# Seven tiles that can be empty, moved from the end of a loop over 43 tiles to every sixth place

**Profile.** The page is one execution under the profiler, slowest core; times in us unless marked ns, Lnnn a source line. Parts: engine busy times, 40 slices in busy tenths (PEclk is TensorE's granted clock), DMA queues, the critical chain, the costliest instruction groups (busy, mean ns, idle before and its releaser), DMA issues.

```text
span 554.0 us, 12525 instructions
## 1 busy us (share of the span) xinstructions
PE 433.0 (78%) x4530; PEld 254.7 (46%) x4531; DVE 297.5 (54%) x515; ACT 221.1 (40%) x328; POOL 228.5 (41%) x145
## 2 busy tenths in 40 slices
PE   1489999996895436455669499999999999999930
PEld 0467777775553324442223244545445454545410
DVE  5888899941372642279285733443434343343472
ACT  0457777754132969484633311211112121211240
POOL 2666656630010669965500333243333424333332
PEclk9989999989587858658699989999999999999965
DMA  9897977999478998999495001111111111111110
GB/s 301 314 399 260 375 291 258 378 394 330 142 270 338 367 397 321 390 354 382 159 354 201 5 16 51 42 52 49 40 60 40 59 42 59 42 41 55 38 39 1
DMA packets 44871, 106.75 MB, mean 193 GB/s; under 512 B 4576, under 2 KB 5664, under 8 KB 44832
## 3 DMA queue, kind: packets, MB, share of 16 engines
q1 hardware_dynamic: 37904, 95.42, 46.6%
q0 software_dynamic: 4816, 10.06, 5.6%
q10 hardware_dynamic: 2112, 0.71, 0.6%
HBM read 96.25 MB, written 11.88 MB: 195 GB/s over the span
## 4 chain that ended last, share of the span: by engine, by line
PE 58%; DMA 14%; DVE 10%; issue 5%; ACT 5%; POOL 5%; SPq 1%; POOLq 0%; DVEq 0%; ACTq 0%
PE banks L1831 34%; DMA big<-in_q 5%; DMA big<-in_moe_w 5%; PE banks L1818 3%; PE banks L1431 3%; POOL big L525 2%; PE banks L1465 2%; DMA ring<-in_moe_w 2%; PE banks L1480 2%; POOL big L557 2%; PE banks L1508 2%; ACT big L721 2%; PE banks L1603 2%; PE banks L1683 2%; PE banks L1628 1%
## 5 line engine op out<-in xcount | busy, mean ns | idle before, releaser
L1831 PE MATMUL banks<-big,work 128*128 x864 | 193.4, 380 | 0.5 <-issue 0.5
L1831 PEld LDWEIGHTS banks<-big,work 128*128 128x128 f16 x864 | 83.4, 98 | 95.1 <-issue 2.5
L903 ACT ACTIVATE work<-banks 128x512 f16<-128x512 f32 x86 | 46.6, 595 | 181.7 <-PE banks L1831 163.3
L1366 DVE TENSOR_SCALAR work<-banks,tok,unscale 128x512 f32<-128x512 f32 x43 | 34.8, 810 | 124.4 <-PE banks L1831 119.0
L581 POOL DMA_INDIRECT out<-work,token_of x43 | 43.7, 1015 | 129.3 <-DVE split_ct L1348 115.2
L574 POOL DMA_INDIRECT tok<-token_rows,token_of x43 | 44.1, 1025 | 44.2 <-DVE token_of L1250 26.3
L1358 DVE SCALAR_TENSOR_TENSOR work<-banks,work 128x512 f16<-128x512 f32 x86 | 55.2, 684 | 0.3 <-ACT work L903 0.3
L525 POOL TENSOR_TENSOR big<-big 128x1152 f32<-128x1152 f32 x16 | 33.6, 2120 | 32.1 <-DVE big L963 32.1
L1431 PE MATMUL banks<-big 64*64 64x128 f32 x1152 | 38.1, 281 | 9.3 <-ACT big L607 6.0
L518 POOL TENSOR_TENSOR big<-big 128x2304 f32<-128x2304 f32 x8 | 32.4, 4054 | 25.0 <-DVE big L944 25.0
L1431 PEld LDWEIGHTS banks<-big 64*64 64x64 f32 x1152 | 33.9, 139 | 13.6 <-issue 6.5
(11 more groups left out here) (224 smaller groups left out, 655.0 us busy)
## 6 DMA issues: line engine op xcount, KB each, us to landing
ring<-in_moe_w SPq DMA_DIRECT2D x12, 2048.0 KB, 11.0
big<-in_moe_w SPq DMA_DIRECT2D x9, 2048.0 KB, 13.6
big<-in_moe_w SPq DMA_DIRECT2D x10, 1024.0 KB, 12.1
big<-in_k SPq DMA_DIRECT2D x8, 1152.0 KB, 5.8
big<-in_q SPq DMA_DIRECT2D x8, 1152.0 KB, 11.8
big<-in_v SPq DMA_DIRECT2D x8, 1152.0 KB, 9.2
kvg<-in_moe_w SPq DMA_DIRECT2D x4, 1024.0 KB, 7.3
ring<-in_moe_w SPq DMA_DIRECT2D x4, 1024.0 KB, 10.4
```

The costliest lines, as they stand in the source:

```text
L903: act.activation(h_hi[n][:, b * 512:(b + 1) * 512], psum[2 * n + b], ACT.Relu).then_inc(h_hi_ready, 1)
L1366: dve.tensor_scalar(y_out[n], psum[4 + n], srt[:, ds(t, 1), NS], unscale[:, ds(ev, 1)], ALU.mult, ALU.mult).then_inc(y_scaled, 1)
L1831: last = pe.matmul(psum[4 + n], h[n][:, j * P:(j + 1) * P], w_pair[:, ds(ev, 1), w, j, :].rearrange("p o n -> p (o n)"), start=j == 0 and ...
```

**Timings so far.**

| what | value |
|---|---|
| median of 3 runs | 549.73 us (548.12 to 550.54) |
| the profiled execution | 555.85 us, its span 554.0 us |
| TensorE matmuls | 433.0 us busy, 78% of the span |
| VectorE, ScalarE, GpSimd | 54%, 40%, 41% of the span |
| second product (L1831) | 864 matmuls, which are 24 for each of 36 tiles |
| first product (L1818) | 304 matmuls, which are 8 for each of 38 tiles |
| chain of work that ended last | TensorE 58%, of which the second product's line is 34% of the span |

**Task.**

```python
def _moe2_ref(x, w_gate, w_output_gate, w1, w2):        # N, D, E, F = 4608, 512, 8, 1024
    logits = x @ w_gate
    e_idx = np.argmax(logits, axis=1)
    ...
    for e in range(E):
        mask = e_idx == e
        ...
        h = np.maximum(x[mask] @ w1[e], 0.0)
        ye = h @ w2[e]
        out[mask] = gate_w[mask, None] * eom[mask, e, None] * ye
```

**Modification.** The 43 tiles keep their numbers, but the loop visits them in another order: the place p stands for tile `tile_at(p)`, which is five of the sure tiles and then one of the seven that can lie past the end, and so on; the last place has tile 35. A branch now stands at every sixth place, one around its first product and another around its second. The rows, their transposes and the two halves of the hidden layer have three buffers instead of two and are made earlier: on TensorE step p transposes the rows of place p+4, on VectorE step p takes those of p+5 and makes the low half of p+2. The wait for `y_scaled` stands ahead of the first product instead of between the two. The gathers count on three semaphores instead of four. The loops on TensorE and VectorE have six places in their body instead of two and four, and their first and last places are written out. The rows, transposes and outputs move to a buffer that is free by then. In the diff removed code is shown for the buffers alone; the functions of before stand above.

```diff
-        split_c = split_ct[:, :].bitcast(F16).rearrange("p (a n c) -> p a n c", a=2, n=2)
...
-        c_rows = split_c[:, 0]
-        c_stack = split_c[:, 1]
-
...
+        c_rows, c_stack = [ring_b[:, a:a + 3 * P // 2].bitcast(F16).rearrange("p (n c) -> p n c", n=3) for a in (1024, 1280)]
...
-        h_hi = [work[:, n * 512:n * 512 + 512].bitcast(F16) for n in (0, 1)]
-        h_lo = [work[:, n * 512:n * 512 + 512].bitcast(F16) for n in (2, 3)]
-        y_out = [work[:, n * 512:n * 512 + 512] for n in (4, 5)]
+        h_hi = [work[:, n * 512:n * 512 + 512].bitcast(F16) for n in (0, 1, 2)]
+        h_lo = [work[:, n * 512:n * 512 + 512].bitcast(F16) for n in (3, 4, 5)]
+        y_out = [ring_b[:, n * 512:n * 512 + 512] for n in (0, 1)]
...
-        gathered = [sem(f"gathered{n}") for n in range(4)]
+        gathered = [sem(f"gathered{n}") for n in range(3)]
...
+        def tile_at(p):
+            g, i = divmod(p, 6)
+            return NT + g if i == 5 else 5 * g + i
...
             pool.wait_ge(table_written, 16)
             pool.wait_ge(cT_copied, 3)
...
+            def gather(p):
+                t = tile_at(p)
+                if p >= 3:
+                    pool.wait_ge(c_rows_ready, p - 2)
                 pool.indirect_dma_start(
                     out=srt[:, t, :], out_offset=None, in_=table,
                     in_offset=bass.IndirectOffsetOnAxis(ap=token_of[:, t:t + 1].bitcast(U32), axis=0),
...
+                    bounds_check=N - 1, oob_is_err=False).then_inc(gathered[p % 3], 16)
+            def store(p, n):
+                t = tile_at(p)
+                pool.wait_ge(y_scaled, p + 1)
                 pool.indirect_dma_start(
                     out=out, out_offset=bass.IndirectOffsetOnAxis(ap=token_of[:, t:t + 1].bitcast(U32), axis=0),
                     in_=y_out[n], in_offset=None, bounds_check=N - 1, oob_is_err=False).then_inc(y_stored[n], 16)
...
             pool.wait_ge(token_ready, 1)
             pool.wait_ge(rows_cleared, 1)
...
+            for p in range(8):
+                gather(p)
+            for p in range(TILES):
+                store(p, p % 2)
+                if p + 8 < TILES:
+                    gather(p + 8)
...
         def _(act):
...
+            def relu(p, n, m, reused):
                 for b in (0, 1):
...
+                    act.wait_ge(h_done, 2 * p + (b + 1))
...
+                        act.wait_ge(y_done, p - 2)
+                    act.activation(h_hi[m][:, b * 512:(b + 1) * 512], psum[2 * n + b], ACT.Relu).then_inc(h_hi_ready, 1)
+            for p in (0, 1, 2):
+                relu(p, p % 2, p, False)
+            with act.Fori(0, (TILES - 7) // 6) as h:
+                for i in range(3, 9):
+                    relu(6 * h + i, i % 2, i % 3, True)
+            for p in range(TILES - 4, TILES):
+                relu(p, p % 2, p % 3, True)
...
         def _(dve):
...
             dve.wait_ge(g_split, E)
...
+            def take(p, t, m, count):
                 dve.wait_ge(gathered[m], count)
...
+                dve.tensor_copy(c_rows[:, m, :].rearrange("p (a s) -> p a s", a=2), src).then_inc(c_rows_ready, 1)
+            def turn(p, m):
+                dve.wait_ge(cs_done, p + 1)
+                dve.tensor_copy(c_stack[:, m, :], psum[7][:, 0:P // 2].bitcast(F16)).then_inc(cs_copied, 1)
+            def low(p, n, m):
                 for b in (0, 1):
...
+                    dve.wait_ge(h_hi_ready, 2 * p + (b + 1))
...
+                    dve.scalar_tensor_tensor(h_lo[m][:, part], psum[2 * n + b], 0.0, h_hi[m][:, part],
...
+            def finish(p, t, n, stored):
...
+                dve.wait_ge(y_done, p + 1)
...
                     dve.wait_ge(y_stored[n], 16 * stored)
...
+            for p in (0, 1, 2):
+                take(p, tile_at(p), p, 16)
...
+            turn(2, 2)
+            take(3, tile_at(3), 0, 32)
+            turn(3, 0)
+            take(4, tile_at(4), 1, 32)
+            low(0, 0, 0)
+            low(1, 1, 1)
+            def step(p):
+                if p + 4 < TILES:
+                    turn(p + 4, (p + 4) % 3)
+                if p + 5 < TILES:
+                    take(p + 5, tile_at(p + 5), (p + 5) % 3, 16 * ((p + 5) // 3 + 1))
+                if p + 2 < TILES:
+                    low(p + 2, p % 2, (p + 2) % 3)
+                finish(p, tile_at(p), p % 2, p // 2 if p >= 2 else None)
+            for p in range(6):
+                step(p)
+            with dve.Fori(1, TILES // 6 - 1) as h:
+                for i in range(6):
+                    turn(6 * h + (i + 4), (i + 4) % 3)
+                    take(6 * h + (i + 5), 5 * h + (i + 4) if i else h + NT, (i + 5) % 3, 32 * h + 16 * ((i + 5) // 3 + 1))
+                    low(6 * h + (i + 2), i % 2, (i + 2) % 3)
+                    finish(6 * h + i, 5 * h + i if i < 5 else h + NT, i % 2, 3 * h + i // 2)
+            for p in range(TILES - 7, TILES):
+                step(p)
...
         def _(pe):
...
+            def turn(p, m, reused=True):
+                pe.wait_ge(c_rows_ready, p + 1)
...
+                    pe.wait_ge(cs_copied, p)
+                pe.transpose(psum[7][:, 0:P // 2].bitcast(F16), c_rows[:, m, :], ident16[:, :]).then_inc(cs_done, 1)
...
             def expert_of(t):
...
+            def hidden(t, n, m, sure=True, ev=None):
...
+                                  c_stack[:, m, :], start=True, stop=True)
+                    if sure and j % 4 == 3:
...
+            def second(t, n, m, ev=None):
...
+                for j in range(FC):
+                    for h, w in ((h_hi, 0), (h_hi, 1), (h_lo, 0)):
+                        last = pe.matmul(psum[4 + n], h[m][:, j * P:(j + 1) * P],
+                                         w_pair[:, ds(ev, 1), w, j, :].rearrange("p o n -> p (o n)"),
+                                         start=j == 0 and h is h_hi and w == 0, stop=j == FC - 1 and h is h_lo)
+                return last
+            def constant():
+                return pe.matmul(psum[6][0:2, 0:2], ones16[:, :], ones16[:, :], start=True, stop=True)
+            def unsure_hidden(t, n, m):
+                over = pe.value_load(ended[0:1, ds(t, 1)], min_val=0, max_val=E)
+                with pe.If(over < E):
+                    hidden(t, n, m, False)
+                constant().then_inc(h_done, 2)
+            def unsure_second(t, n, m):
+                over = pe.value_load(ended[0:1, ds(t, 1)], min_val=0, max_val=E)
+                with pe.If(over < E):
+                    second(t, n, m)
+                constant().then_inc(y_done, 1)
+            def ready(p, reused=True):
+                pe.wait_ge(cs_copied, p + 3)
+                pe.wait_ge(h_hi_ready, 2 * p + 2)
+                pe.wait_ge(h_lo_ready, 2 * p + 2)
...
+                    pe.wait_ge(y_scaled, p - 1)
...
+            turn(1, 1)
...
+            hidden(0, 0, 0, ev=first[0])
+            turn(2, 2)
...
+            hidden(1, 1, 1, ev=first[1])
+            turn(3, 0)
...
+            def step(p, reused=True, ev=None, after=None):
+                if p + 4 < TILES:
+                    turn(p + 4, (p + 4) % 3)
+                if p + 2 < TILES:
+                    ready(p, reused)
+                    if p % 6 == 3:
+                        unsure_hidden(tile_at(p + 2), p % 2, (p + 2) % 3)
+                    else:
+                        hidden(tile_at(p + 2), p % 2, (p + 2) % 3, ev=after)
+                else:
+                    pe.wait_ge(h_hi_ready, 2 * p + 2)
+                    pe.wait_ge(h_lo_ready, 2 * p + 2)
+                    pe.wait_ge(y_scaled, p - 1)
+                if p % 6 == 5:
+                    unsure_second(tile_at(p), p % 2, p % 3)
+                else:
+                    second(tile_at(p), p % 2, p % 3, ev).then_inc(y_done, 1)
+            step(0, False, first[0], first[2])
+            step(1, False, first[1])
+            for p in range(2, 6):
+                step(p)
+            with pe.Fori(1, TILES // 6 - 1) as h:
+                for i in range(6):
+                    turn(6 * h + (i + 4), (i + 4) % 3)
+                    ready(6 * h + i)
+                    if i == 3:
+                        unsure_hidden(h + NT, i % 2, (i + 2) % 3)
+                    else:
+                        hidden(5 * h + (i + 2 if i < 3 else i + 1), i % 2, (i + 2) % 3)
+                    if i == 5:
+                        unsure_second(h + NT, i % 2, i % 3)
+                    else:
+                        second(5 * h + i, i % 2, i % 3).then_inc(y_done, 1)
+            for p in range(TILES - 7, TILES):
+                step(p)
...
```

More of the change, by code:

```diff
@@ L42, in vision_block_kernel @@
     TILES = (N - E) // P + E
-    assert B % 3 == 2 and (D, NS, R * 2, C * R, J * J) == (64, 32, P, S, C) and DC == HP and 4 * NS == P and TILES % 4 == 3
+    assert B % 3 == 2 and (NT, TILES) == (36, 43) and (D, NS, R * 2, C * R, J * J) == (64, 32, P, S, C) and DC == HP and 4 * NS == P and TILES % 4 == 3
     WORDS = M * F // P
@@ L572, in _ @@
```

(74 more changed lines are left out.)

**Forecast.** TensorE was taken to set the pace where the change acts; a gain of 19 us less 15 us given back by empty places left 4 us saved, so 545.5 us was predicted, range 539 to 553.

**After the run.** Run time went up by 3.9%.

The changed kernel takes 572.35 us (568.59 to 575.38) against 550.13 us for the kernel before, a ratio of 1.0391 with a 95% interval of 1.0349 to 1.0433: 3.9% slower. The profiled execution spans 569.9 us, 15.9 us more than the one before, although the stages ahead of the loop were some 4 us quicker in it: the loss lies in the loop.

What follows compares the result with a forecast made beforehand.

Steps and rivals of the forecast that it cites:

- a gain of 19 us: In the loop: 14.6 us of end waits, about 0.9 of first products, about 2.5 of loop jumps and 1 at the start.
- 15 us given back: On TensorE, the cost of empty places among full ones: 2.2 us for each of six and 1.6 for the last.
- The waits behind the last full tile, 14.6 us, fall away.: At the loop's end, seven empty places spread among full ones let their waits lie under matmuls, saving 14.6 us.
- Two idle first products, 0.9 us.: On TensorE, the change takes away two idle first products, about 0.9 us.
- Twelve loop jumps at 0.21 us, 2.5 us.: In the loop, some 12 jumps fall away at 0.21 us each, about 2.5 us, read from VectorE's alternating finishes.
- About 1 us at the start.: At the loop's start, earlier work may close gaps before the second tile's long product: 1 us.
- The two gaps: At the start, gaps of 0.6 and 0.5 us before the second tile's long product, which earlier work may close.
- Each empty place costs 2.2 us, by a wait for VectorE and a start with an empty queue.: On TensorE, each of six empty places costs 2.2 us: a first product, transpose wait for VectorE's copy, and empty-queue restart.
- The last empty place, 1.6 us.: On TensorE, the last of the seven empty places gives back 1.6 us.
- The other way to end: branches and a longer loop leave TensorE without instructions, 554 us.: On TensorE, another 1.5 us per round of six, 7 to 10 us more, about 554 us; chance of slower 0.21.

**Why the prediction was wrong.**

Forecast were 545.5 us, 539 to 553, by a gain of 19 us and 15 us given back; measured were 572.35, 22 us slower than before.

The main cause: among full tiles an empty place costs TensorE 5.8 us (a round of five full places and an empty one takes 34.20 us, five full places 28.40), where at the end of the loop it had cost 2.1 (14.6 us for seven). Six such places are 34.8 us, and the last empty place costs another 1.9; the tail gives back 14.6 and two first products 0.9. That makes 21.2 us, and from the second tile's long product to the last finish the loop took 20.8 us longer in the profiles. With the old order of the tiles put back alone, and all else as changed, the kernel took 551.17 us, 0.9989 of the time before.

Point by point:

- *The waits behind the last full tile, 14.6 us, fall away.* Right: the last finish now follows the last long product directly.
- *Two idle first products, 0.9 us.* Right: 288 matmuls instead of 304.
- *Twelve loop jumps at 0.21 us, 2.5 us.* Wrong. The forecast took the 0.21 us from VectorE's finishes, which stood 5.58 and 5.79 us apart in turn. TensorE's long products were 5.68 or 5.69 us apart before the change and are so in the loop of six places. An alternation on an engine that waits isn't a cost of the engine it waits for. TensorE's time line before the change:

```profile
501.21 5.34 PE L1831 MATMUL banks<-big,work 128*128 x24
...
506.89 5.34 PE L1831 MATMUL banks<-big,work 128*128 x24
```

- *About 1 us at the start.* Right in size: from VectorE's first copy of gathered rows to the second tile's long product it was 15.2 us before and is 14.4. The two gaps are gone, but the 0.8 is a balance that the forecast didn't see: the first tile's long product now starts 8.7 us behind that copy instead of 5.9, and it no longer runs in part at 1.2 GHz, which had cost it about 1 us.
- *Each empty place costs 2.2 us, by a wait for VectorE and a start with an empty queue.* This is the step that failed: the path was rightly named, but two of its terms were left out and the sum of the rest was put too low. The wait of the transpose behind the finish was rightly read (1.1 us forecast, 1.18 measured). Of the 5.80 us of a round the trace gives 1.04 to the time from the constant (the matmul that signals for the empty place) to this transpose, 1.06 and 0.78 to the gaps ahead of the two products, 0.69 to the first product that takes 1.14 us, where in the flow the long product starts 0.45 behind its start, and 1.70 to the second that takes 7.04 instead of 5.34; the rest, 0.5, is mainly the step's own first product. The terms that the forecast itself named (half a microsecond for the step's first product, 1.1 for the wait, 0.7 for the slower first product behind it, 0.5 ahead of the second) add up to 2.8, more than the 2.2 that it put down, and measured 3.0. For the gap of 1.06, mostly a load of an expert's number, and for the 1.70 of a lower clock, 2.8 together, it had no term.
- *The last empty place, 1.6 us.* Nearly right: the last long product waited 1.75 us for a finish, 1.9 us in all.
- *The other way to end: branches and a longer loop leave TensorE without instructions, 554 us.* The side was right and the cause wrong. With the branches left out the kernel took 570.64 us, with the same 10.02 us between the starts of the long products around an empty place and 33.95 us for a round instead of 34.20; no run shows the 1.5 us per round that the forecast gave to missing instructions. The Trainium skill ("Runtime: NRT & Kernel Launch", Instruction fetch mechanics) says that a taken branch whose target isn't yet fetched stalls the engine. No run here shows such a stall.

The largest term that was missing is the clock. Ahead of its fall there were 4.7 us between two long products in which TensorE was idle for more than half the time, with two first products, a transpose and a constant in them; from 0.6 us into the next long product the granted clock read 0.50, 1.2 GHz of 2.4, for about 3.4 us. With the gaps filled by matmuls that nobody reads, and all waits left in place, the product behind took 5.35 us and the kernel 561.37 us, some 11 less than the changed kernel; six rounds at 1.7 us are 10.2. The Trainium skill ("TensorE: Matmul & The Clock Gate", Part 1: The HAM clock gate) names two states of this clock gate, 1.2 and 2.4 GHz. The trace agrees: around an empty place it reads 0.50 or 1.00, with 0.68 and 0.61 in the two stretches in which it changes.

What isn't clock hangs on the order of TensorE's own instructions. With its two waits for VectorE put later in the step the kernel took 550.20 us; with the loads of the expert numbers put ahead of those waits, and the waits left, 551.48. The first shortens the gap between the long products by 1.9 us, the second by 1.6, and the clock then stays up behind six and five of the six empty places. Both together took 550.27 us: the round, with the clock up, is 30.65 us, as with the late waits alone (30.64), 2.25 above five full places. So even mended, an empty place in the middle costs about what it cost at the end, and the mended kernels are within 0.6% of the one before. What those last 2.25 us are made of beyond the gaps for which the profile shows nothing that TensorE waited for (0.29 and 0.74 us with the late waits) and the slow first product stays open.

**What to carry to other kernels.**

A short step in a full pipeline isn't free: price it by everything that the next step must wait for, from an engine that is still at the step before, and by the control work that otherwise lies under a long product (here loads of numbers; branches and loop jumps showed next to no cost). Read the restart from rows in full, add all its terms, and look at the granted clock behind any thin stretch of the busiest engine. A tail of waits can only be hidden under other work if the waits don't stand in that work's own queue.

**What was not expected of the hardware.**

TensorE's clock fell to 1.2 GHz behind each of six empty places of the changed kernel, though small matmuls stood in the 4.4 to 4.7 us between the long products. Like stretches went either way: without the branches it fell behind one of 4.1 us and stayed up behind one of 4.5; with the loads put earlier it fell behind one of 3.0 us and stayed up behind four others of 3.0; with both edits together it fell behind one of six. With the waits put later, or the gaps filled with matmuls, it stayed up behind all six. So the length of the thin stretch alone didn't decide it here. Behind a wait, a load of one number into a register held TensorE's next product up by 0.7 to 0.8 us, as the gaps show that went away with the loads put earlier (1.06 to 0.34 us, 0.78 to nothing). A first product of 8 matmuls took 1.1 us behind such a gap, at a granted clock of 1.00, where in the flow the next product starts 0.45 us behind its start. The skipping of a whole second product by a branch showed next to no cost: a round took 33.95 us without the branches and 34.20 with them.
